# Linear attention on one core: its small matmuls issued alternately to tiles of the array, and three steps per chunk made two

**Profile.** One profiled execution on the slowest core, in us unless ns is written; L12 is line 12 of the kernel. 1 busy time (PEld: TensorE's weight loads), 2 busy tenths in 40 slices (PEclk: granted clock), 3 DMA queues, 4 the chain that ended last, 5 costly groups with the idle time before them and its releaser, 6 DMA issues.

```text
span 1130.0 us, 18852 instructions
## 1 busy us (share of the span) xinstructions
PE 1072.8 (95%) x5681; PEld 927.4 (82%) x5682; DVE 496.8 (44%) x956; ACT 437.3 (39%) x770; POOL 160.3 (14%) x175
## 2 busy tenths in 40 slices
PE   6999999999999999999999999288899999999996
PEld 5888888888888888888888998266788788888885
DVE  4552355355355355355355454767432653222221
ACT  2643433433433433433433444356433453122121
POOL 3100000001011010000011000311212331221120
PEclk9999999999999999999999999579999999999999
DMA  7531111111111121121011000288511831111110
GB/s 269 216 127 38 38 66 38 38 66 38 39 66 38 38 66 38 32 72 38 19 66 38 28 1 18 95 326 309 204 37 37 321 117 38 37 55 38 38 42 21
DMA packets 28620, 91.72 MB, mean 81 GB/s; under 512 B 4047, under 2 KB 4175, under 8 KB 23313
## 3 DMA queue, kind: packets, MB, share of 16 engines
q1 hardware_dynamic: 23760, 76.48, 19.1%
q0 software_dynamic: 4800, 14.42, 3.8%
HBM read 78.30 MB, written 13.89 MB: 82 GB/s over the span
## 4 chain that ended last, share of the span: by engine, by line
PE 88%; DVE 3%; DMA 3%; issue 2%; ACT 1%; POOL 1%; DVEq 0%; ACTq 0%; SPq 0%; POOLq 0%
PE ps L1069 24%; PE ps L1054 24%; PE ps L1184 13%; PE ps L1159 13%; PE ps L991 4%; PE ps L1002 4%; PE ps L1169 2%; PE ps L1032 2%; DMA arena<-w 2%; PE ps L1018 2%; DVE W L864 1%; PE ps L1143 1%; ACT W L567 1%; DMA arena<-kT 1%; DMA small_tab<-table 1%
## 5 line engine op out<-in xcount | busy, mean ns | idle before, releaser
L1069 PE MATMUL ps<-W,GS 128*128 128x512 f32 x1152 | 293.6, 399 | 1.1 <-DVE GS L705 1.1
L1054 PE MATMUL ps<-XS,W 128*128 128x384 f32 x1536 | 290.0, 337 | 2.0 <-DVE XS L677 1.4
L1054 PEld LDWEIGHTS ps<-XS,W 128*128 128x128 f32 x1536 | 272.3, 188 | 14.0 <-DVE arena L701 1.8
L1069 PEld LDWEIGHTS ps<-W,GS 128*128 128x128 f32 x1152 | 210.1, 188 | 47.3 <-DVE GS L705 1.9
L1159 PE MATMUL ps<-W,XS 128*128 (+1 forms) x720 | 180.5, 401 | 5.2 <-DVE XS L868 3.4
L1184 PE MATMUL ps<-W,XS 128*128 (+1 forms) x696 | 168.7, 399 | 8.0 <-DVE XS L874 6.1
L508 ACT ACTIVATE arena<-ps 128x384 f32<-128x384 f32 x128 | 62.8, 491 | 292.4 <-PE ps L1054 287.2
L1159 PEld LDWEIGHTS ps<-W,XS 128*128 128x128 f32 x720 | 136.0, 192 | 33.8 <-issue 4.8
L1184 PEld LDWEIGHTS ps<-W,XS 128*128 128x128 f32 x696 | 130.7, 191 | 35.3 <-issue 9.0
L701 DVE SCALAR_TENSOR_TENSOR arena<-ps,arena 128x384 f32<-128x384 f32 x128 | 71.0, 555 | 131.3 <-ACT arena L512 131.3
L716 DVE CUSTOM_DVE_ANT_0 arena<-arena 128x512 bf16<-128x512 f32 x168 | 119.6, 748 | 0.0
(11 more groups left out here) (128 smaller groups left out, 749.1 us busy)
## 6 DMA issues: line engine op xcount, KB each, us to landing
arena<-w SPq DMA_DIRECT2D x32, 1024.0 KB
arena<-kT SPq DMA_DIRECT2D x24, 256.0 KB, 2.9
arena<-qT SPq DMA_DIRECT2D x24, 256.0 KB, 3.2
arena<-v SPq DMA_DIRECT2D x24, 256.0 KB, 2.7
arena<-k SPq DMA_DIRECT2D x24, 256.0 KB, 2.9
x_rows<-arena SPq DMA_DIRECT2D x24, 256.0 KB, 2.9
arena<-w_in SPq DMA_DIRECT2D x4, 1024.0 KB, 7.2
arena<-w_out SPq DMA_DIRECT2D x4, 1024.0 KB, 7.2
```

The costliest lines, as they stand in the source:

```text
L1054: last = pe.matmul(ps_h[g % 2], w_in_s[a][:, g // 4, k_, (g % 4) * P:(g % 4 + 1) * P], xs[half][b][:, k_, :], start=(k_ == 0 and a + b == ...
L1069: last = pe.matmul(ps_x[s], GS[:, g % 2, a, s * P:(s + 1) * P], w_out_s[b][:, g, :], start=(g == 0 and a + b == 0), stop=(g == GF - 1 and ...
```

**Old kernel.**

- median of 3 runs: 1130.2 us
- the profiled execution, first to last instruction: 1130.0 us
- PE busy: 1072.8 us, 95%
- PE on the chain that ended last: 88%
- DVE, ACT, POOL busy: 496.8, 437.3, 160.3 us
- chunks at the start: 0 to 32 us
- blocks of dense strips: 32 to 704 us (the last without attention from 629)
- routing and experts: the rest

**Task.**

```python
state = zeros(B, H, D, D)                      # B=4, H=8, S=768, D=64
for t in range(S):                             # decayed linear attention
    state = gamma[h] * state + outer(k[t], v[t])
    y[t] = scale * q[t] @ state
x = y.transpose(0, 2, 1, 3).reshape(3072, 512)
h = x @ w_in                                   # 512 -> 2048
g = maximum(h, 0) + log1p(exp(-abs(h)))        # softplus
x = g @ w_out                                  # 2048 -> 512
# then: each token goes to the best of 8 experts,
# out = gate * (maximum(x @ w1[e], 0) @ w2[e])
```

**Patch.**

- Scores of all 8 heads are issued in one go, even and odd heads in turn (upper and lower half of the rows), even heads to one bank and odd heads to the next.
- Values of all 8 heads are issued in one go, in the order 0, 2, 1, 3, 4, 6, 5, 7, so that the left and right half of the columns take turns.
- The state update is 8 products of 64x64 outputs, left and right in turn, in place of 4 of 128x128; the state is kept without the zero blocks (64 columns per head pair in place of 128).
- The state's output is 8 products in 64x64 mode, over the four quarters of the array, in place of 4 in 128x128 mode; it now comes last in the chunk.
- A chunk has two places in a block in place of three: all scores at steps 0, 5, 10 and all else at steps 2, 7, 12. The output is added up in the two banks that held the scores.
- The masked scores of the odd heads lie in `kT_c` from chunk 3 on, so the load of the next kT waits for the end of the chunk. The rows of `w_in` are permuted on the host to match the new order of heads.

```diff
-A1_AT, A2_AT, A3_AT = [0, 5, 10], [1, 6, 11], [3, 8, 13]
+START_AT = [0, 5, 0]
+A1_AT, A2_AT = [0, 5, 10], [2, 7, 12]
...
+        def probs_of(half, c):
+            return probs_even if half == 0 else start_odd if isinstance(c, int) and c < SUB else kT_c
+        def spot(h):
+            return h % 2, slice((h // 2) % 2 * HD, ((h // 2) % 2 + 1) * HD), slice(h // 4 * P, (h // 4 + 1) * P)
...
                 if not first:
-                    sp.wait_ge(s_qk, 2 * c)
+                    sp.wait_ge(s_qk if isinstance(c, int) and c <= SUB else s_att, c)
                 sp.dma_start(kT_c, kT[b_at(b), :, src].rearrange("o p n -> (o p) n")).then_inc(s_kT, 16)
...
-                for a in range(2):
-                    rows = slice(a * HD, (a + 1) * HD)
-                    dve.tensor_tensor(blk(state, PAIRS)[rows, :, rows], blk(ps_s, PAIRS)[rows, :, rows],
-                                      sdec[rows, c6, :].unsqueeze(2).broadcast_to([HD, PAIRS, HD]),
-                                      ALU.mult).then_inc(s_state, 1)
+                dve.tensor_tensor(blk(state, PAIRS), blk(ps_s, PAIRS),
+                                  sdec[:, c6, :].unsqueeze(2).broadcast_to([P, PAIRS, HD]),
+                                  ALU.mult).then_inc(s_state, 1)
...
+            def heads(b, c6, at=0):
                 c = b * CB + c6
+                pe.wait_ge(s_kT, 16 * (c + 1))
+                pe.wait_ge(s_qT, 16 * (c + 1))
+                if at == 0 and not (isinstance(c, int) and c == 0):
+                    pe.wait_ge(s_xlo, 1 if isinstance(c, int) and c < SUB else c)
+                for h in range(H):
                     rows = slice((h % 2) * HD, (h % 2 + 1) * HD)
                     cols = slice((h // 2) * P, (h // 2 + 1) * P)
+                    last = pe.matmul(ps[:, at + h % 2, cols], kT_c[rows, cols], qT_c[rows, cols],
                                      start=True, stop=True)
                 last.then_inc(s_qk, 1)
+            def attend_to(b, c6, at=0):
                 c = b * CB + c6
+                pe.wait_ge(s_v, 16 * (c + 1))
                 if c6:
                     pe.wait_ge(s_qd, c + 1)
+                    pe.wait_ge(s_state, (CB - 1) * b + c6)
                 if c6 < CB - 1:
                     pe.wait_ge(s_kd, c + 1)
+                pe.wait_ge(s_probs, 2 * c + 2)
+                for h in (0, 2, 1, 3, 4, 6, 5, 7):
+                    bank, out_rows, out_cols = spot(h)
+                    last = pe.matmul(ps[out_rows, at + bank, out_cols], v_c[:, h * HD:(h + 1) * HD],
+                                     probs_of(h % 2, c)[:, (h // 2) * P:(h // 2 + 1) * P], start=(h < 4),
+                                     stop=True, skip_group_check=True)
+                if c6 < CB - 1:
+                    for h in range(H):
+                        rows = slice((h % 2) * HD, (h % 2 + 1) * HD)
+                        head = slice(h * HD, (h + 1) * HD)
+                        last = pe.matmul(blk(ps_s, PAIRS)[rows, h // 2, :], k_c[:, head], v_c[:, head],
+                                         start=(c6 == 0 and h < 2), stop=True, skip_group_check=True)
+                if c6:
+                    for h in range(H):
+                        bank, out_rows, out_cols = spot(h)
+                        rows = slice((h % 2) * HD, (h % 2 + 1) * HD)
+                        last = pe.matmul(ps[out_rows, at + bank, out_cols], blk(state, PAIRS)[rows, h // 2, :],
+                                         blk(qd, PAIRS)[rows, h // 2, :], start=False, stop=True,
+                                         skip_group_check=True)
                 last.then_inc(s_att, 1)
```

More of the change, by code:

```diff
@@ L133, in build @@
         qd = part(D)
-        probs = part(D)
-        state = part(D)
+        probs_even = part(D)
+        state = part(PAIRS * HD)
         soft = [part(BLK), part(BLK)]
-        probs1 = arena[:, used[0] - 2 * BLK:used[0] - 2 * BLK + D]
+        start_odd = arena[:, used[0] - 2 * BLK:used[0] - 2 * BLK + D]
         x_out = [part(D) for _ in range(3)]
@@ L476, in x_high @@
                 act.wait_ge(s_att, c + 1)
-                act.activation(xs[par][0][:, :, cols], blk(ps_y, PAIRS), ACT.Copy).then_inc(s_xhi, 1)
+                act.activation(x_of(xs[par][0], cols), y_of(at), ACT.Copy).then_inc(s_xhi, 1)
             def piece_high(n):
@@ L484, in _ @@
             for c6 in range(SUB):
-                x_high(0, c6)
+                x_high(0, c6, START_AT[c6])
                 piece_high(c6)
@@ L646, in _, with masked @@
         def _(dve):
-            dve.memset(state, 0.0).then_inc(s_init, 1)
             dve.sem_inc(s_lgc, 1)
             dve.wait_ge(s_dec, 16)
-            def masked(b, c6, half, dst=probs, src=ps_qk):
+            def masked(b, c6, half, at=0):
                 c = b * CB + c6
[L654 to L657, removed]
+                dve.wait_ge(s_qk, c + 1)
+                if not (isinstance(c, int) and c == 0):
                     dve.wait_ge(s_att, c)
-                dve.tensor_tensor(dst, src, decay[:, half * 512:(half + 1) * 512], ALU.mult).then_inc(s_probs, 1)
+                dve.tensor_tensor(probs_of(half, c), ps[:, at + half, :], decay[:, half * 512:(half + 1) * 512],
+                                  ALU.mult).then_inc(s_probs, 1)
             def read_state(b, c6):
@@ L976, in _ @@
         def _(pe):
-            def heads(b, c6, half, dst=ps_qk):
+            def heads(b, c6, at=0):
                 c = b * CB + c6
[L981 to L988, removed]
+                pe.wait_ge(s_kT, 16 * (c + 1))
[3 more added lines that the diff above has]
+                for h in range(H):
@@ L1025, in attn3 @@
-            def attn3(b, c6, src=probs):
-                c = b * CB + c6
-                last = values(b, c6, 1, src)
+                    pe.wait_ge(s_state, (CB - 1) * b + c6)
                 if c6 < CB - 1:
                     pe.wait_ge(s_kd, c + 1)
[L1030 to L1033, removed]
+                pe.wait_ge(s_probs, 2 * c + 2)
@@ L1036, in _ @@
             for c6 in range(SUB):
[L1037 to L1040, removed]
+                heads(0, c6, START_AT[c6])
+                attend_to(0, c6, START_AT[c6])
             def strip_h(i, half, g):
```

46 lines of the change are left out of this document (22 added, 24 removed).

**Predicted.** TensorE (PE) was taken to bound the kernel, with nothing making it wait among strips. Span 1130.0 us, less 57.5 in 21 chunks, plus 3.3 at the start, gave 1075.8, so 1076 us; range 1070 to 1082 (60%).

**Effect.** Faster: a run takes 4.6% less time than it did.

The changed kernel takes 1078.84 us (median of 4 runs, 1077.01 to 1084.13) against 1130.64 us beside it: a ratio of 0.9537, 95% interval 0.9502 to 0.9572. The forecast was 1076 us.

What follows compares the result with a forecast made beforehand.

Steps and rivals of the forecast that it cites:

- halves run at once: In the attention products, two halves of the array work side by side, each stream keeping its pace, for rows and columns.
- waits that the prediction put at nothing: ACT and DVE work behind a chunk, the odd heads' mask, kT and q loads, POOL's decays: no added time among strips.
- second stream's later start: In each group of a chunk the second stream starts a little later: 0.06 us in all.
- full chunk (14): Fourteen chunks among strips with all four products: 3.71 us each in place of 6.56, 2.85 us less.
- first of a batch (3): Three first chunks of a batch, without state output: 3.03 us in place of 5.66, 2.63 us less each.
- last of a batch (4): Four last chunks, without state update: 3.24 us in place of 5.66, 2.42 us less each.
- start: Before the first strip, values and update both wait for POOL's decayed k: 3.3 us longer, ends 0 and +6.5.
- five changes of mode: Tiling-mode changes in a full chunk, five in place of seven, 0.18 us each: 0.90 us, before 1.23.
- Start in strict order: Rival: matmul records start in program order, so streams overlap less; 11 us more, 1087 us; 12%.
- Issue as the limit: Rival: TensorE's issue limits each of a chunk's four groups to 1.22 us; 38 us more, 1114 us; 5%.
- new forms run less side by side: Rival: update's weight loads go one at a time, state output's quarters by twos; 15 us more, 1091 us; 16%.
- The slower side: Rival: alternating tiles gives no overlap, a full chunk takes 0.6 us more than before; 1142 us; 4%.

Runs made afterwards that it cites:

- grouped state output: Changed kernel with the state output ordered quarter after quarter of the array, four records in each, instead of alternating; 1083.1 us (1 run).
- the changed kernel's second profile: Changed kernel run once more without edits, on the same chip as the kernel with the wait behind the values; median 1080.3 us (6 runs).
- moved wait: Changed kernel with the wait for POOL's decayed k moved from ahead of the values to behind them, ahead of the update; 1077.0 and 1077.3 us.
- grouped values: Changed kernel with the values of the four left-column heads in a row, then the four right-column ones; 1095.7 us (1 run).
- scores by threes: Changed kernel with the scores' halves alternating after three heads instead of one, order 0, 2, 4, 1, 3, 5, 6, 7; 1088.5 us (1 run).

**Why the prediction was right.**

**What bounds, and that halves run at once: right.** PE is busy for 99.2% of the blocks (537.47 of 541.80 us), and 16 records in two streams take what 8 took. The waits that the prediction put at nothing were nothing among the chunks: TensorE waited for POOL's decay three times, all at the start, and for DVE behind no chunk (L1064 waited for it 1.3 us in all, in the first and in the last block, L1069 1.1 us before). The 0.06 us for the second stream's later start was too much: the two start 7 ns apart (in the grouped state output all four within 40 ns).

**The sizes, term by term,** from the timelines of the two kernels:

| term | forecast | measured |
|---|---|---|
| full chunk (14) | -2.85 | -3.02 |
| first of a batch (3) | -2.63 | -2.73 |
| last of a batch (4) | -2.42 | -2.57 |
| sum of the 21 | -57.5 | -60.8 |
| other changes in the blocks | 0 | +3.8 |
| start | +3.3 | +4.1 |
| behind the blocks | 0 | +0.8 |
| span | -54.2 | -52.1 |

A full chunk costs 3.56 us where 3.71 were forecast. Scores, values and update came as reckoned: 8 paces of 0.112, 0.109 and 0.058 us make 0.90, 0.87 and 0.47, the last for a form that no row had. The state output takes 4 paces of 0.109, 0.44 in place of 0.50, and the 0.06 for the second stream fell away. The five changes of mode cost 0.89 us, where 0.90 were forecast, but not 0.18 each: the two around the scores 0.39 together (1.29 - 0.90), the three others 0.50 (2.27 - 0.87 - 0.47 - 0.44). With the 6.58 in place of 6.56 before, that makes the 0.17 us between 2.85 and 3.02.

That the total came within 2.1 us of the spans' forecast is partly luck: 3.3 us more were saved in the chunks, and the start, the blocks and the part behind them together took 5.4 us more than forecast.

**The term that was missed** is the 3.8 us in the blocks (57.0 in place of 60.8 us less), which I had at nothing; PE's idle time there grew by 3.2. About 0.9 is in the first block, the rest mostly in the fourth and sixth, which last 79.59 and 79.09 us where their like last 77.20. Both follow the return of the loop. In the fourth:

```profile
274.46 1.86 PE L1049 MATMUL ps<-XS,W 128*128 128x384 f32 x9 [0.60 <-DVE arena L713]
277.69 0.79 PE L1049 MATMUL ps<-XS,W 128*128 128x384 f32 x3 [1.37 <-issue]
```

The sixth block has such a gap too, 1.26 us, and the changed kernel's second profile 1.40 and 1.20. Before, the same blocks had 0.5 and 1.2 us over their like and no gap of this kind. In every edit above these two blocks last 1.4 to 4.0 us over their like. Why TensorE issues nothing for 1.37 us in the middle of a strip no run here tells.

**The start**: the step (values and update stand behind POOL's decay) is what the moved wait showed. The size was 0.8 us under the 4.1 of this profile; the changed kernel's second profile has 35.38, 2.9 over before. By the starts of ACT's copy behind each chunk (13.11, 20.89, 31.10 us before; 14.85, 25.16, 35.21 after), chunk 0 added 1.7 us (1.3 forecast), 0.5 of it because POOL's decayed k came that much later (11.98 against 11.44), chunk 1 added 2.5 (1.2 to 3.1), and chunk 2 gave 0.2 back (-3 to +2).

**The time itself**: the sum was made on the span of 1130.0 us and the result compared with whole executions, which are longer than their spans by 1.8 us (1079.7 against 1077.9). By spans the forecast was 1075.8 and the measurement 1077.9.

**The rivals.** Start in strict order fell: the Trainium skill (TensorE: Matmul & The Clock Gate, Part 3, The mechanism) has matmuls start and end in the program's order, but in the grouped values records of L1022 start before the last three of L1015, which come earlier in the program, and the start lists above fit only if records of one tile start before earlier ones of another; the measurement decides. Issue as the limit fell: in the state output the records of the four quarters start 7 ns apart, and all 16 within 0.40 us. That the new forms run less side by side fell with the update, whose two streams keep a record per 0.058 us each. The slower side needed alternation without overlap; grouped or alternating, streams overlapped in each run. (By its own terms a first chunk would there be 0.45 us less and not 0.55, which moves its 1142 by 0.3.)

**What to carry to other kernels.**

Where a product uses half or a quarter of the array, put products of different tiles, but of one mode, next to each other, in runs of at most four records (two fp32 matmuls) per tile, or by single matmuls, which saved another 0.07 us for the scores; gather the modes, since each change cost about 0.17 to 0.2 us here and a change of tile nothing. Look for the row where two halves happen to meet: here it told that they run at once. When steps are merged, look at which wait each of them brings along: the merged step waits for the last of them before its first instruction, and one of the three waits of chunk 0 (the decayed k) belonged to the second product only.

**What the runs showed of the hardware beside that.**

The starts in the runs above fit a simple picture: a half of the array holds four records, one running and three waiting, and TensorE hands records out in the program's order up to the first one whose tile is full. It was drawn from the start lists of three runs (549 and 554 ns; 0 and 13; 0 to 40), and it gave the start list of scores by threes beforehand (331 and 1214 ns, worked out as 0.33 and 1.2 us). A quarter takes at least four; whether more, no run shows. In one tile, fp32 records with 64 columns of weights follow one another every 0.058 us with 64 moving columns and every 0.109 with 128, and two halves, or four quarters with 128 moving columns, keep that pace at once (the four quarters start their records 160, 109 and 109 ns after one another).
